# Handover from routed experts to a gated network: no work for an absent tile, three root steps, a shared first block

### What does this kernel compute?

```python
# attention with a decaying state, batch 4, heads 8, 768 steps, head size 48 -> x (3072, 384)
# experts: E = 8, F = 1024, one for each token
logits = x @ w_gate + modality_bias[modality_id]
e_idx = argmax(logits, axis=1)
gate_w = softmax(logits)[e_idx]
for e in range(E):
    h = maximum(x[mask_e] @ w1[e], 0.0)
    out[mask_e] = gate_w[mask_e, None] * (h @ w2[e])
# last network: d_ff = 1536
rms = sqrt(mean(x * x, axis=-1) + 1e-06)
xn = x / rms * rms_g
g = xn @ w_gate2
return (g * (1.0 / (1.0 + exp(-g))) * (xn @ w_val)) @ w_out
```

### What does the change do?

- `no_half` no longer turns and splits a tile behind a lone half (TensorE, ScalarE, VectorE), and GpSimd no longer gathers for it nor for a tile two behind the last.
- In the sync engine, kept weights are passed on as soon as the load before has landed; before, it waited until those weights were split.
- The reciprocal root takes three refinement steps of three operations; before, four steps of four. The mean times -0.5 is computed once in `guess`.
- For the first block VectorE makes the high part of the first third; before, ScalarE made all three.
- The first products of a block alternate between gate and value for each third of the input.
- 9 fillers before the first tile's turn; before, 7.

```diff
--- before.py
+++ after.py
@@ -67,7 +67,7 @@
 IDS = 2
 EARLY = NT - NC
 KEEP_CHOICE = 8
-KEEP_GATHER = 7
+KEEP_GATHER = 9
 
 FF = 1536
 FFC = FF // P
@@ -75,7 +75,7 @@
 FS = FB // P
 NB = B * S // FB
 NEXT = 3
-NEWTON = 4
+NEWTON = 3
 ROOT_GUESS = 0x5f3759df
 EPS = 1e-6
 FW = 2 * KD * P + DM
@@ -129,6 +129,7 @@
         scale = sb("scale", [P, FS])
         correction = sb("correction", [P, FS])
         halved = sb("halved", [P, FS], I32)
+        less_half = sb("less_half", [P, FS], F32)
 
         logits = ExitStack()
         sb("before_logits", [P, FFC * FW + FFC * FW // 2], F32, logits)
@@ -499,17 +500,17 @@
                 sp.wait_ge(x_st[p], 16 * NT // 2)
 
 
-            def load(w, j, n):
+            def load(w, j, before):
 
                 def work():
                     expert = sp.value_load(tile_expert[0:1, bass.ds(j, 1)], min_val=0, max_val=E - 1)
                     for q in range(EQ):
-                        wait(sp, w_split, n + q - EQ + 1)
+                        wait(sp, w_split, EQ * before + q - EQ + 1)
                         sp.dma_start(w_raw[:, q], w[bass.ds(expert, 1), q].rearrange("e p n -> (e p) n")).then_inc(raw_ld[q], 16)
 
                 def keep():
                     for q in range(EQ):
-                        wait(sp, w_split, n + q - EQ + 1)
+                        wait(sp, raw_ld[q], 16 * before)
                         sp.sem_inc(raw_ld[q], 16)
 
                 if_fresh(sp, j, work, keep)
@@ -522,8 +523,8 @@
             n_whole, n_half = counts(sp)
 
             def item(i):
-                load(w2, i, 2 * EQ * i + EQ)
-                load(w1, i + 1, 2 * EQ * i + 2 * EQ)
+                load(w2, i, 2 * i + 1)
+                load(w1, i + 1, 2 * i + 2)
 
             def tile(j, pieces):
                 if isinstance(j, int) and j == 0:
@@ -657,19 +658,18 @@
             n_tiles = pool.value_load(tile_counts[0:1, 2:3], min_val=FULL, max_val=TILES)
             gather(1)
 
-            def tile(j):
-                if j + 2 <= TILES:
-                    gather(j + 2)
-                scatter(j)
-
             def rest(j):
                 with pool.If(j < n_tiles):
-                    tile(j)
+                    if j + 2 <= TILES:
+                        with pool.If(j + 1 < n_tiles):
+                            gather(j + 2)
+                    scatter(j)
                     if j + 1 < TILES:
                         rest(j + 1)
 
             for j in range(FULL):
-                tile(j)
+                gather(j + 2)
+                scatter(j)
             rest(FULL)
 
         @block.scalar
@@ -837,9 +837,6 @@
                 leave_out(j, s)
 
             def no_half(j):
-
-                wait(act, xg_ps, j + 2)
-                tile_high()
                 wait(act, ye_ready, SUB * j + 1)
                 act.sem_inc(ye_ready, 1)
 
@@ -849,7 +846,8 @@
                 wait(act, xn_ps, KD * i + k + 1)
                 nc.scalar.activation(xn_hi[:, k, :], ps_xn(i, k), ACT.Copy, scale=rms_gain[:, k:k + 1]).then_inc(xn_high, 1)
 
-            for k in range(KD):
+            act.wait_ge(xn_high, 1)
+            for k in range(1, KD):
                 block_high(0, k)
 
             def gated(i):
@@ -1192,7 +1190,7 @@
                     tile_low(j + 1)
                 next_weights(i)
 
-            over_tiles(dve, tile, half_tile, lambda j: tile_low(j + 1), n_whole, n_half)
+            over_tiles(dve, tile, half_tile, lambda j: None, n_whole, n_half)
 
 
             def means(i):
@@ -1205,21 +1203,20 @@
 
                 wait(dve, mean_ready, i + 1)
                 v.tensor_scalar(halved[:], mean[:].bitcast(I32), 1, None, ALU.logical_shift_right).then_inc(guess_ready, 1)
-                wait(dve, guess_ready, 2 * i + 1)
+                v.tensor_scalar(less_half[:], mean[:], -0.5, None, ALU.mult).then_inc(guess_ready, 1)
+                wait(dve, guess_ready, 3 * i + 1)
                 v.tensor_scalar(scale[:].bitcast(I32), halved[:], -1.0, float(ROOT_GUESS), ALU.mult, ALU.add).then_inc(guess_ready, 1)
-                wait(dve, guess_ready, 2 * i + 2)
+                wait(dve, guess_ready, 3 * i + 3)
 
             def refine(i, n):
 
-                at = 3 * NEWTON * i + 3 * n
+                at = 2 * NEWTON * i + 2 * n
                 wait(dve, scale_ready, NEWTON * i + n)
                 v.tensor_tensor(correction[:], scale[:], scale[:], ALU.mult).then_inc(newton, 1)
                 wait(dve, newton, at + 1)
-                v.tensor_tensor(correction[:], correction[:], mean[:], ALU.mult).then_inc(newton, 1)
+                v.tensor_tensor(correction[:], correction[:], less_half[:], ALU.mult).then_inc(newton, 1)
                 wait(dve, newton, at + 2)
-                v.tensor_scalar(correction[:], correction[:], -0.5, 1.5, ALU.mult, ALU.add).then_inc(newton, 1)
-                wait(dve, newton, at + 3)
-                v.tensor_tensor(scale[:], scale[:], correction[:], ALU.mult).then_inc(scale_ready, 1)
+                v.scalar_tensor_tensor(scale[:], correction[:], 1.5, scale[:], ALU.add, ALU.mult).then_inc(scale_ready, 1)
 
             def normalise(i):
                 wait(dve, scale_ready, NEWTON * (i + 1))
@@ -1236,6 +1233,8 @@
             for n in range(NEWTON):
                 refine(0, n)
             normalise(0)
+            dve.wait_ge(xn_ps, 1)
+            v.tensor_scalar(xn_hi[:, 0, :], ps_xn(0, 0), rms_gain[:, 0:1], None, ALU.mult).then_inc(xn_high, 1)
             for k in range(KD):
                 block_low(0, k)
 
@@ -1447,7 +1446,7 @@
                     turn_tile(j + 1)
                 down(i, j, s, True)
 
-            over_tiles(pe, tile, half_tile, lambda j: turn_tile(j + 1), n_whole, n_half)
+            over_tiles(pe, tile, half_tile, lambda j: None, n_whole, n_half)
             n_tiles = pe.value_load(tile_counts[0:1, 2:3], min_val=FULL, max_val=TILES)
 
 
@@ -1462,19 +1461,24 @@
 
             for k in range(KD):
                 turn_block(0, k)
-            pe.wait_ge(xg_split, 2 * n_tiles + 2)
+            pe.wait_ge(xg_split, 2 * n_tiles)
             pe.wait_ge(fw_lo, FFC)
+
+            def turns(f):
+
+                if f:
+                    return [(n, k) for n in range(2) for k in range(KD)]
+                return [(n, k) for k in range(KD) for n in range(2)]
 
             def gated(i):
                 for f in range(FFC):
                     wait(pe, prod_ready, FFC * i + f - 1)
-                    for n, dst in enumerate((ps_g[f % 2], ps_v[f % 2])):
-                        for k in range(KD):
-                            if f == 0 and n == 0:
-                                wait(pe, xn_split, KD * i + k + 1)
-                            cols = slice((n * KD + k) * P, (n * KD + k + 1) * P)
-                            last = product(dst, (ffn_hi[:, f, cols], ffn_lo[:, f, cols]),
-                                           (xn_hi[:, k, :], xn_lo[:, k, :]), k == 0, k == KD - 1)
+                    for n, k in turns(f):
+                        if f == 0 and n == 0:
+                            wait(pe, xn_split, KD * i + k + 1)
+                        cols = slice((n * KD + k) * P, (n * KD + k + 1) * P)
+                        last = product((ps_g, ps_v)[n][f % 2], (ffn_hi[:, f, cols], ffn_lo[:, f, cols]),
+                                       (xn_hi[:, k, :], xn_lo[:, k, :]), k == 0, k == KD - 1)
                     last.then_inc(gv_ps, 1)
                 if isinstance(i, int) and i == 0:
                     pe.wait_ge(ye_ready, SUB * n_tiles)
```

### What does the profiler show before the change?

The page is one execution under the profiler, slowest core; times in us unless marked ns, Lnnn a source line. Parts: engine busy times, 40 slices in busy tenths (PEclk is TensorE's granted clock), DMA queues, the critical chain, the costliest instruction groups (busy, mean ns, idle before and its releaser), DMA issues.

```text
span 848.1 us, 14762 instructions
## 1 busy us (share of the span) xinstructions
PE 818.8 (97%) x5253; PEld 745.2 (88%) x5253; DVE 339.4 (40%) x678; ACT 298.7 (35%) x738; POOL 154.4 (18%) x146
## 2 busy tenths in 40 slices
PE   8999986899999999996999999999999999999998
PEld 7898874799999999994889889988988898898888
DVE  6989997733326312214341143034114402521320
ACT  6888872334436322322221222022212302221220
POOL 5998651211212222111000000000000000000000
PEclk9999998999999999998999999999999999999999
DMA  8888732433344211011000100100010010000001
GB/s 251 277 263 265 246 119 94 145 125 105 122 155 145 76 48 47 23 62 42 1 1 29 46 1 10 66 0 0 19 56 0 2 41 32 0 19 19 1 1 38
DMA packets 29053, 63.37 MB, mean 75 GB/s; under 512 B 4786, under 2 KB 17358, under 8 KB 28992
## 3 DMA queue, kind: packets, MB, share of 16 engines
q1 hardware_dynamic: 24224, 52.71, 19.5%
q0 software_dynamic: 3584, 9.46, 3.4%
q10 hardware_dynamic: 1184, 0.45, 0.2%
HBM read 49.62 MB, written 14.56 MB: 76 GB/s over the span
## 4 chain that ended last, share of the span: by engine, by line
PE 80%; DVE 3%; issue 1%; ACT 0%; DVEq 0%; ACTq 0%
PE bank L1402 78%; PE bank L1460 1%; PE bank L1395 1%; DVE row_hot L1090 1%; DVE w_lo L1121 0%; PE bank L1297 0%; DVE col_hot L1087 0%; DVE correction L1216 0%; DVE correction L1220 0%; DVE scale L1222 0%; DVE correction L1218 0%; DVE xg_lo L1125 0%; DVE place L1077 0%; ACT xg_hi L766 0%; DVEq L362 0%
## 5 line engine op out<-in xcount | busy, mean ns | idle before, releaser
L1402 PE MATMUL bank<-xn_hi,ffn_hi 128*128 128x512 f32 x432 | 168.3, 390 | 0.0
L1402 PE MATMUL bank<-xn_hi,ffn_lo 128*128 128x512 f32 x432 | 168.2, 389 | 0.0
L1402 PE MATMUL bank<-xn_lo,ffn_hi 128*128 128x512 f32 x432 | 168.1, 389 | 0.0
L1250 DVE TENSOR_TENSOR prod<-silu,bank 128x512 f32<-128x512 f32 x72 | 49.5, 688 | 279.6 <-ACT silu L863 279.6
L863 ACT ACTIVATE silu<-bank 128x512 f32<-128x512 f32 x72 | 43.1, 598 | 219.4 <-PE bank L1402 219.4
L1402 PE MATMUL bank<-ffn_hi,hh 128*128 128x384 f32 x288 | 97.1, 337 | 0.0
L1402 PEld LDWEIGHTS bank<-xn_hi,ffn_hi 128*128 128x128 f32 x432 | 81.2, 188 | 17.5 <-DVE xn_lo L1231 0.5
L1402 PE MATMUL bank<-ffn_hi,hl 128*128 128x384 f32 x288 | 96.3, 334 | 0.0
L1402 PE MATMUL bank<-ffn_lo,hh 128*128 128x384 f32 x288 | 96.3, 334 | 0.0
L1402 PEld LDWEIGHTS bank<-xn_hi,ffn_lo 128*128 128x128 f32 x432 | 81.1, 188 | 16.8
L1402 PEld LDWEIGHTS bank<-xn_lo,ffn_hi 128*128 128x128 f32 x432 | 81.1, 188 | 16.7
(11 more groups left out here) (181 smaller groups left out, 1287.0 us busy)
## 6 DMA issues: line engine op xcount, KB each, us to landing
rk_in<-rk_t SPq DMA_DIRECT2D x24, 448.0 KB, 4.2
rkn_in<-rk_n SPq DMA_DIRECT2D x24, 384.0 KB, 4.8
ffn_raw<-ffn_w SPq DMA_DIRECT2D x12, 576.0 KB, 3.8
w_raw<-w SPq DMA_DIRECT2D x16, 384.0 KB, 4.5
y_in<-y_tok SPq DMA_DIRECT2D x6, 770.0 KB, 4.4
v_in<-v_n SPq DMA_DIRECT2D x24, 192.0 KB, 4.1
x_tok<-x_sb SPq DMA_DIRECT2D x24, 192.0 KB, 2.3
out<-o_sb SPq DMA_DIRECT2D x24, 192.0 KB, 1.9
```

The costliest lines, as they stand in the source:

```text
L1250: v.tensor_tensor(prod[f % 2][:], silu[f % 2][:], ps_v[f % 2], ALU.mult).then_inc(prod_ready, 1)
L1402: last = pe.matmul(dst, left[a], right[b2], start=first and n == 0, stop=end and n == 2)
```

### What were the times without the change?

| what | value |
|---|---|
| time, median of 3 (lowest to highest) | 851.55 us (849.99 to 854.68) |
| profiled execution: its time, and its span in the trace | 849.91 us, 848.1 us |
| TensorE busy | 818.8 us (97%) |
| VectorE, ScalarE, GpSimd busy | 339.4, 298.7, 154.4 us |
| mean granted TensorE clock | 0.988 |
| granted clock, 384 to 388, 388 to 392, 392 to 396 us | 0.93, 0.50, 0.72 |
| granted clock, 150 to 156, 156 to 162 us | 0.95, 0.77 |
| TensorE idle in all: before the first block's turn, before the first tile's turn | 6.9 us, 0.8 us |
| load of a block's rows (770 KB), issue to landing | 4.3 us |
| one operation of a refinement, and from one start to the next | 0.16 to 0.17 us, 0.20 us |

### Did it help?

The kernel now needs 0.58% less time.

The changed kernel takes 846.06 us (median; 844.21 to 850.42), against 851.55 us before on the same chip: a ratio of 0.9942, 95% interval 0.9917 to 0.9968. It is faster by 5.5 us. Forecast were 842.3 us, between 839.5 and 845.5: the way was right, the size too large. The profiled execution took 847.37 us with a span of 845.4 us.

A forecast was written before the change was run, and what follows sets the result against it. TensorE, 97% busy, was taken to bound the kernel, so its idle stretches could be won. Gains of 8.2 + 1.0 + 0.3 less 0.3 make 9.2 us: 842.3 us forecast, range 839.5 to 845.5.

The forecast's parts named there:

- TensorE turns the first block 8.2 us earlier: Handover from expert stage to last network: without the absent tile's split, turning starts about 382.8 instead of 391.00 us.
- The turning keeps full clock and gives 1 us: First block's turning before the last network: 3.17 us at clock 0.50 become about 1.7, of which about 1 us counts.
- The shared first part and the new order of the first products give 0.3 us: Start of the last network: part of the split on VectorE and reordered first products gain 0.3 us.
- The fillers cost 0.3 us: Before the first tile's turn: two more fillers of 0.83 us each, partly repaid by a better clock; 0.3 us booked.
- The strongest way to a slower time: Fillers delay the first tile without lifting the clock, and handover branches cost the gap replaced: about 856 us; slower 0.01.

### Why the kernel got faster, and by 5.5 us and not by 9

The main cause of the gain is that nothing is done any more for the tile behind the lone half. With that work alone put back, the kernel took 850.61 us, a ratio to the kernel before of 1.001 (0.9985 to 1.0034), and the stretch from the last expert product to the first product of the last network took 11.06 us instead of 6.80 (12.21 before). Before, ScalarE and VectorE split a tile that does not exist after the last expert product, and VectorE could begin on the first block of the last network only behind it. By the traces, the mean of the first block now comes 0.76 us after the last expert product instead of 4.64, which is 3.9 us; the roots take 2.38 instead of 3.93 us, another 1.55; together that is the 5.4 us by which the stretch got shorter. The share of the roots is read from the traces and was not tried alone.

The forecast was a gain of 9.2 us, in four terms:

- **TensorE turns the first block 8.2 us earlier.** It said: VectorE starts on the roots 0.4 to 1.4 us after its last expert piece, and 1 us is enough for the branches and register loads that the old gap hid. This step failed, and it is the largest part of the missing gain (2.8 us). Measured against the last expert product, the turn came 9.04 us after it before and 3.61 after it now, 5.4 us earlier. VectorE stood for 4.11 us between the last hidden units and the mean, waiting for no engine and for no data (the block's rows had been asked for at 305 us), and 3.07 us of it in the jump over the second half and the six further halves that this input never needs. With the code of the further pairs, which this input never runs, left out of all five programs, that step took 0.45 us, the whole stretch 4.04 instead of 6.80 us, and the turn came 1.00 us after the last expert product: the term is then worth 8.0 us. That kernel took 843.48 us, 8.5 us below the kernel before and within the range forecast. With the code left out for VectorE alone, VectorE's stand fell to 1.50 us, but TensorE showed one of its own of 2.06 us behind the second of the twelve turns, the stretch took 6.52 us and the kernel 846.10. So two engines stood side by side, and taking the stand from one gave almost nothing. TensorE's stand lay behind the second turn and not at a jump; it went when all five programs were shortened, and which part of the code it hangs on was not tried.
- **The turning keeps full clock and gives 1 us.** It gave nothing: 3.17 us before and after. TensorE had still idled for 3.61 us, the granted clock fell from 1.00 to 0.50 at about 389 us, among the turns, and came back at about 392. The term was also too large by itself. In the kernel with the code left out of all programs, the idle time was 1.00 us, the clock stayed at 1.00 and the turning took 2.19 us (1.7 were forecast); yet the first product came 3.04 us after the first turn instead of 3.19, 0.15 us sooner and not 1 us. The first four turns follow VectorE's normalising of 1.41 us, and the split of the first part, 1.5 us on VectorE, is done almost as late as the slow turns were (about 391.0 us against 391.12 in the changed kernel). In the changed kernel the slow stretch reached into the first products, and the rest of the kernel took 0.4 us longer (454.3 against 453.9), which is within what traces differ by.
- **The shared first part and the new order of the first products give 0.3 us.** From the start of the turning to the first product it took 3.17 us before and 3.19 after. VectorE makes the high part in 0.75 us where ScalarE took 0.69. Nothing was gained.
- **The fillers cost 0.3 us.** They cost nothing that can be measured: the first expert product comes 1.3 us later, and the expert products are through 1.3 to 1.5 us sooner. With seven fillers in the changed kernel both went back, the sum of the two stretches was 251.4 us either way, and the kernel took 846.44 us instead of 846.06.

The strongest way to a slower time was that the branches, with fetches of code, cost as much as the gap that they replace. That branches over skipped code cost time was right and its size was not: 3.1 us in one jump of VectorE out of a gap of 9. It was given to the slow side alone, where it belonged in the sum of the likeliest case.

Why the jump is dear is not shown. The Trainium skill, "Runtime: NRT & Kernel Launch", section "Instruction fetch mechanics", says that a taken branch to a target outside the current two 16 KiB pages waits for a transfer of the target's page. It gives no time for it; 3.07 us are this case's. By that rule, the runs agree in that the step hangs on code that is not executed. The queues do not settle it. In the changed kernel, between 381.9 and 385.0 us, the only transfers were one packet of 0.02 MB on one instruction queue and one of 0.01 MB on the other, and with the code left out of all programs none ran between 382.2 and 383.0. But with it left out for VectorE alone the same two packets ran between 378.8 and 381.0, where VectorE's step took 0.45 us (378.90 to 379.35). So they are not by themselves what VectorE waited for, and the profile does not say which engine a queue serves. Whether the length of the skipped code or only where its page boundaries fall decides was not tried.

Not settled are the first 130 us: they do the same work in all kernels and differed by 2.7 us among six traces.

### What carries over to other kernels?

When work is taken out of a gap, ask what else each engine does in that gap, row by row: the way through branches stands in the profile as "issue" (1.3 us on TensorE and 1.9 us on ScalarE in this gap before the change) and becomes the limit once the work is gone. It can stand on several engines side by side: here the shorter code took 0.3 us off the stretch from the last expert product to the last network when VectorE alone had it, and 2.8 us when all programs had it. Code for rare cases that lies nested between the common path and its continuation is paid for by those who skip it. An idle time that shrinks can still be followed by the lower clock: it was after 3.6 us here and not after 1.0 us. And a faster clock gives only what the other engines' work behind it leaves: turning 1 us quicker brought the first product 0.15 us sooner.

### What did the runs show of the hardware?

- A jump over unexecuted code for seven halves took VectorE 3.07 us (3.28 us in the kernel with seven fillers); over the code for one half it took 0.45 us.
- TensorE stood after two turns, not before the first: with VectorE's code alone shortened, the first two of twelve turns ran at 382.92 and the other ten from 385.42 us. With all programs shortened this stand was gone.
- Fillers at half clock are longer: 18 pieces took 8.23 us in a stretch in which the granted clock was 0.50 for 5 us, against 14 pieces in 5.79 us, and yet the longer row of fillers cost the kernel nothing that can be measured.
